# Attention by whole tiles in plain fp32 instead of half tiles in stacked, split fp32

## What was changed

Attention goes by whole tiles of eight heads. q and k stay plain fp32, four heads in partitions 0 to 39 and four in partitions 64 to 103; the state lies in the same two groups. The matmuls of own outputs are cut in two tiles of 64 columns, those of the state's outputs in two groups of rows times two of columns, those of the state's sums in two groups of columns. The splits of q, k and the state and the transfers that stack them are gone. Exponentials and the weighing of scores work on 1024 columns at once after the first two tiles, whose halves are handled one by one. Scaling by the root mean square moves from ScalarE to VectorE, its epsilon is a column of y, and one small VectorE operation per tile goes. The masks are loaded once a head group and spread by engines, the gates are loaded in two pieces, `k_sb` and `y` have two buffers. The buffers are laid out in another order, with a filler of 68 values a partition, so that those of the dense products start at one place mod 512.

```diff
-HALF_AT = dict(zip([0, 1, 2, 3, 4, 5, 6, 7, 9, 11, 13, 14, 15, 16, 17, 18, 19, 20, 21, 23, 25, 26],
-                   range(FIRST, HALVES + 2)))
+WEIGH_AT = {1: 2, 3: 3, 5: 4, 8: 5, 11: 6, 14: 7, 17: 8, 20: 9, 23: 10, 26: 11}
+COMBINE_AT = {u + 1: t for u, t in WEIGH_AT.items()}
+TURN_AT = {u + 2: t for u, t in WEIGH_AT.items()}
...
+        sb("to_line", [P, TO_LINE])
+        x_hi = sb("x_hi", [P, 3, B * S], F32R)
+        x_lo = sb("x_lo", [P, 3, B * S], F32R)
...
+            def load_qk(t):
+
+                need(sp, att_out, t - 2)
                 for i in range(2):
...
-            def spread_qk(j):
-
-                (m, i), st = group_of(j), qk_st[j % 4]
-                mine = slice(D * i, D * i + D)
-                sp.wait_ge(qk_split, m + 1)
-                if j >= FIRST + 4:
-                    sp.wait_ge(att_out, j - 3)
-                for part, (q, k) in enumerate(((0, 2), (0, 3), (1, 2))):
-                    sp.dma_start(st[D * part:D * part + D].bitcast(F32),
-                                 qk_parts[mine, q:k + 1:k - q].bitcast(F32)).then_inc(spread_in[j % 4], 16)
+                    sp.dma_start(qk[t % 3][HALF * i:HALF * i + D], qk1[2 * t + i]).then_inc(qk_in[t % 3], 16)
...
+            def exponential(t):
+
+                act.wait_ge(arg_done, 2 * t + 2)
+                act.wait_ge(att_out, t - 1)
+                nc.scalar.activation(prob[t % 2][:].rearrange("p h s -> p (h s)"), inter_ps, ACT.Exp).then_inc(exp_done, 2)
...
+            def scores(t):
+
+                both = qk[t % 3]
+                pe.wait_ge(qk_in[t % 3], 32 * (t // 3 + 1))
+                if t >= B:
+                    pe.wait_ge(exp_done, 2 * t + 2)
                 for h in range(HG):
                     for i in range(2):
...
+                        mine = slice(HALF * i, HALF * i + D)
+                        mm = pe.matmul(s_ps(t)[:, i, L * h:L * h + L], both[mine, 1, h], both[mine, 0, h],
+                                       start=True, stop=True)
+                mm.then_inc(s_done, 1)
+
+            def own_outputs(t, g):
+
+                pe.wait_ge(p_done, 2 * t + g + 1)
+                pe.wait_ge(v_in[t % 2], 16 * (t // 2 + 1))
+                for h in range(HG * g, HG * g + HG):
+                    for m in range(2):
+                        mine = slice(HALF * m, HALF * m + HALF)
+                        mm = pe.matmul(pv_ps(t)[mine, 0, DV * h:DV * h + DV], prob[t % 2][:, h, mine],
+                                       v_sb[t % 2][:, h], start=True, stop=True)
+                return mm
+
+            def state_outputs(t):
+
+                pe.wait_ge(state_done, updated(t - B))
                 for h in range(HG):
-                    mm = pe.matmul(s_ps(j)[:, L * h:L * h + L], st[:, 1, h], st[:, 0, h], start=True, stop=True)
...
+                    for i in range(2):
+                        rows_i = slice(HALF * i, HALF * i + D)
+                        at = inter_at[i] + DV * h
+                        for m in range(2):
+                            mine = slice(HALF * m, HALF * m + HALF)
+                            mm = pe.matmul(inter_ps[mine, at:at + DV], qk[t % 3][rows_i, 0, h, mine],
+                                           state[t % B][rows_i, h], start=True, stop=True)
+                return mm
...
             for u in range(UNITS):
-                slot = HALF_AT.get(u, -1)
-                t, g = slot // 2, slot % 2
                 gate_products(u)
-                if 0 <= slot < HALVES:
-                    exponents(slot)
-                if FIRST < slot <= HALVES:
-                    outputs(slot - 1)
-                if u in HALF_AT and g == 0 and t <= NT - B:
-                    state_sums(t - 1)
+                if u in WEIGH_AT:
+                    later_exponents(WEIGH_AT[u])
+                if u in COMBINE_AT:
+                    t = COMBINE_AT[u]
+                    if t < NT - B:
+                        state_sums(t)
+                    own_outputs(t, 0)
+                    own_outputs(t, 1)
+                    state_outputs(t).then_inc(att_out, 1)
                 value_products(u)
-                if 0 <= slot < HALVES:
-                    scores(slot)
+                if u in WEIGH_AT:
+                    scores(WEIGH_AT[u])
```

More of the change, by code:

```diff
@@ L32 @@
 LOWEST = -1e30
-HALVES = 2 * NT
-FIRST = 4
+DM_ROOT = float(np.sqrt(DM))
+EPS_ROOT = float(np.sqrt(DM * 1e-6))
+TO_LINE = 68
+TILE_BEFORE_COLS = 2
 SPLIT = 7
@@ L59 @@
 C_SEL = P + 3
-C_END = C_SEL + 2 * B * HG
+C_END = C_SEL + B * H
 HALF_L = L // 2
+HALF = 64
 PARTS = [(0, 1), (1, 2), (2, CH)]
@@ L64, with part_of @@
 ROWS = 2 * GATES
-GROUP = 3
 EARLY = 7
-SQUARES = {2 * t + 2: t for t in range(2, NT)}
-TURNS = {2 * t + 3: t for t in range(2, NT)}
-WARM_START, WARM_ROWS, WARM_SLOT, WARM_TURN = 12, 4, 2, 8
+KEPT = HALF + D
+WARM_START, WARM_ROWS, WARM_TURN = 12, 4, 6
 def updated(t):
     return min(t + 1, NT - B)
[L78 to L95, removed]
+def part_of(t):
+    c = t // B
     return min(p for p in range(len(PARTS)) if c < PARTS[p][1])
@@ L150, in build @@
             c_diag = sb("c_diag", [B * H, CH, B, H], F32, rows)
-            ones = sb("ones", [B * H, D], F32, rows)
-            qk_early = [sb(f"qk_early{n}", [P, 2, HG, L], F32, rows) for n in range(2)]
+            ones = sb("ones", [B * H, P], F32, rows)
         wgv += [sb(f"gv_split{f}", [P, 2, 5, P], F32R) for f in range(EARLY, NF)]
@@ L188, in build @@
-            state = [sba(f"state{b}", [D, H, DV]) for b in range(B)]
-            s_lo = [sba(f"s_lo{b}", [D, H, DV], F32R) for b in range(B)]
-            s_st = [sba(f"s_st{b}", [D3, H, DV], F32R) for b in range(B)]
+            state = [sba(f"state{b}", [P, HG, DV]) for b in range(B)]
+            faded = sba("faded", [P, HG, DV])
         wo[1] += [sb(f"wo2_split{f}", [P, 2 * DM], F32R) for f in range(NF)]
         y_out = [sb(f"y_out{m}", [P, TB]) for m in range(2)]
-        g_ps, v_ps, y_ps = bank[0], bank[1], bank[2:5]
@@ L196, in build @@
[L196 to L206, removed]
@@ L207, in build @@
-        qk_in = sem("qk_in")
-        early_in = [sem(f"early_in{n}") for n in range(2)]
-        spread_in = [sem(f"spread_in{i}") for i in range(4)]
+        heads = lambda x: x[:, 0:DM].rearrange("p (h d) -> p h d", h=H)
+        g_ps, v_ps, y_ps = gv_bank[:, 0], gv_bank[:, 1], (y_bank[:, 0], y_bank[:, 1], tail_bank[:, 0])
+        arg_ps = lambda t: (gv_bank, att_bank)[t] if t < B else att_bank
+        s_ps = lambda t: (y_bank, tail_bank)[t] if t < B else att_bank
+        pv_ps = arg_ps
+        own_ps = lambda t: pv_ps(t)[:, 0, 0:H * DV].rearrange("p (h d) -> p h d", h=H)
@@ new lines, in build @@
+        inter_at = (H * DV, 512)
+        inter_ps = att_bank[:].rearrange("p b n -> p (b n)")
+        state_at = lambda t: 0 if t == 1 else HG * DV
+        xt_ps = lambda t: y_bank[:, 0] if t == 0 else tail_bank[:, 1]
+        cols_ps = lambda p: tail_bank[:, 0] if p == 0 else tail_bank[:, 1]
+        gates_in, gates_rest, consts_in, masks_in, gains_in = (
+            sem(n) for n in ("gates_in", "gates_rest", "consts_in", "masks_in", "gains_in"))
+        qk_in = [sem(f"qk_in{n}") for n in range(3)]
@@ L210, in build @@
+        k_in = [sem(f"k_in{p}") for p in range(2)]
         v_in = [sem(f"v_in{p}") for p in range(2)]
@@ L336, in _ @@
                     load_wo(n)
-                if u not in HALF_AT:
-                    continue
-                slot = HALF_AT[u]
-                t, g = slot // 2, slot % 2
-                if g == 1 and t + 1 < NT:
-                    load_v(t + 1)
-                    load_gate(t + 1)
-                if g == 1 and (slot - 3) // 2 < NT - B:
-                    spread_state((slot - 3) // 2)
-                if g == 0 and t < NT:
-                    load_k(t)
-                if slot + 3 < HALVES:
-                    spread_qk(slot + 3)
-                    m, i = group_of(slot + 3)
-                    if i == 0 and FIRST + GROUP * (m + 1) < HALVES:
-                        load_group(m + 1)
+                if u == -1:
+                    for t in range(B):
+                        load_qk(t + 3)
+                        load_v(t + 2)
+                        load_gate(t + 2)
+                        load_k(t + 2)
+                if u in COMBINE_AT:
+                    t = COMBINE_AT[u]
+                    if t + 3 < NT:
+                        load_qk(t + 3)
+                    if t + 2 < NT:
+                        load_v(t + 2)
+                        load_gate(t + 2)
+                        load_k(t + 2)
             for n in range(B1 - B0):
@@ L365, in _ @@
             nc.gpsimd.memset(ones[:], 1.0).then_inc(setup_pool, 1)
+            for p in range(2):
+                nc.gpsimd.memset(y[p][:, DM:DM + 1], EPS_ROOT).then_inc(setup_pool, 1)
             def less_m(p):
@@ L697, in _ @@
                     round_wo(n)
-                if u in HALF_AT and g == 1 and t < NT:
-                    gate_tanh(t)
```

(129 more changed lines are left out.)

576 lines of the change are left out of this document (209 added, 367 removed).

## The program it belongs to

```python
# mLSTM attention, B, H, S, D = 2, 8, 768, 40, step by step over S
m_new = maximum(f_gate[t] + m, i_gate[t])
f_stab, i_stab = exp(f_gate[t] + m - m_new), exp(i_gate[t] - m_new)
C = f_stab * C + i_stab * outer(v[t], k[t])
n = f_stab * n + i_stab * k[t]
y[t] = sigmoid(o_gate[t]) * (C @ q[t]) / maximum(abs(n @ q[t]), 1.0)
# then two gated layers over the 1536 tokens of 320 values, d_ff = 1536
x = y / sqrt(mean(y * y) + 1e-6) * rms_g
x = (silu(x @ w_gate) * (x @ w_val)) @ w_out
return (sigmoid(x @ w_gate2) * (x @ w_val2)) @ w_out2
```

## Baseline

| | before |
|---|---|
| time | 531.32 us, median of 2 (529.51 to 533.12) |
| span of the profiled execution | 528.4 us |
| TensorE matmul busy | 497.8 us (94%) |
| VectorE, ScalarE, GpSimd busy | 254.8, 195.7, 90.1 us |
| chain that ended last | PE 78%, DMA 6%, SPq 5%, issue 3%, POOL 3%, DVE 3%, ACT 2% |
| DMA | 36.78 MB, 20149 packets |
| TensorE waits over 2 us, first 260 us | L1104 7.6, L1123 4.1, L1231 2.8, L1179 2.2, L1074 2.1 |

### One profiled run, no edit

How to read it: one execution, slowest core, us unless ns; L and a number is a source line. 1 busy time by engine, 2 the same in 40 slices (tenths; PEclk the granted TensorE clock), 3 DMA queues, 4 the chain that set the end, 5 groups by cost and what they waited for, 6 DMA issues and landing times.

```text
span 528.4 us, 7165 instructions
## 1 busy us (share of the span) xinstructions
PE 497.8 (94%) x2575; PEld 414.7 (78%) x2577; DVE 254.8 (48%) x497; ACT 195.7 (37%) x399; POOL 90.1 (17%) x105
## 2 busy tenths in 40 slices
PE   7978739988999999999999999999999999999996
PEld 4738738988988878888888888888888888888884
DVE  4558984767885565453455455322332222323222
ACT  3544543445554353231554356312221222222212
POOL 3357652425462310000000000000000000000000
PEclk8576966999999999999999999999999999999999
DMA  8238852293844230000022320000000000010001
GB/s 207 77 118 229 218 143 89 87 249 106 228 116 135 89 106 2 1 0 0 14 84 86 123 90 30 1 0 0 1 36 15 0 2 0 21 31 0 1 0 51
DMA packets 20149, 36.78 MB, mean 70 GB/s; under 512 B 2610, under 2 KB 11026, under 8 KB 20114
## 3 DMA queue, kind: packets, MB, share of 16 engines
q1 hardware_dynamic: 19666, 36.05, 24.1%
q10 hardware_dynamic: 448, 0.27, 0.3%
HBM read 23.44 MB, written 1.97 MB: 48 GB/s over the span
## 4 chain that ended last, share of the span: by engine, by line
PE 78%; DMA 6%; SPq 5%; issue 3%; POOL 3%; DVE 3%; ACT 2%; POOLq 0%; ACTq 0%; DVEq 0%
PE bank L1179 47%; PE bank L1231 6%; PE bank L1233 6%; PE bank L1232 6%; SPq L271 3%; PE bank L1133 3%; PE bank L1240 3%; PE bank L1239 3%; DMA qk_st<-qk_parts 2%; POOL qk_parts L414 2%; DMA qk_early<-qk 1%; DMA qk_raw<-qk 1%; PE bank L1139 1%; DMA gv_raw<-wgv 1%; PE bank L1104 1%
## 5 line engine op out<-in xcount | busy, mean ns | idle before, releaser
L1179 PE MATMUL bank<-x_hi,gv_split 128*128 128x512 f32 (+1 forms) x790 | 250.1, 385 | 3.5 <-DVE hid L939 2.2
L1179 PE MATMUL bank<-x_lo,gv_split 128*128 128x512 f32 (+1 forms) x474 | 179.1, 380 | 0.0
L1179 PEld LDWEIGHTS bank<-x_hi,gv_split 128*128 128x128 f32 x790 | 148.3, 193 | 33.2 <-issue 3.9
L1179 PEld LDWEIGHTS bank<-x_lo,gv_split 128*128 128x128 f32 x474 | 91.6, 193 | 16.4
L952 DVE TENSOR_TENSOR hid<-hid,bank 128x512 f32<-128x512 f32 x48 | 33.0, 687 | 137.5 <-PE bank L1179 137.5
L605 ACT ACTIVATE hid_hi<-hid 128x512 fp32r<-128x512 f32 (+1 forms) x79 | 46.8, 592 | 128.5 <-DVE hid L952 93.5
L598 ACT ACTIVATE hid<-bank 128x512 f32<-128x512 f32 (+1 forms) x79 | 43.9, 556 | 110.8 <-PE bank L1179 110.8
L959 DVE TENSOR_TENSOR hid_lo<-hid,hid_hi 128x512 fp32r<-128x512 f32 (+1 forms) x79 | 56.3, 713 | 44.6 <-ACT hid_hi L605 44.1
L1231 PE MATMUL bank<-hid_hi,wo_split 128*128 128x512 f32 (+1 forms) x158 | 60.4, 382 | 3.2 <-DVE hid_lo L959 3.2
L1233 PE MATMUL bank<-hid_hi,wo_split 128*128 128x512 f32 (+1 forms) x158 | 58.9, 373 | 0.0
L1232 PE MATMUL bank<-hid_lo,wo_split 128*128 128x512 f32 (+1 forms) x158 | 58.8, 372 | 0.0
(11 more groups left out here) (113 smaller groups left out, 489.0 us busy)
## 6 DMA issues: line engine op xcount, KB each, us to landing
qk_st<-qk_parts SPq DMA_DIRECT2D x60, 160.0 KB
gv_raw<-wgv SPq DMA_DIRECT2D x24, 384.0 KB, 4.5
wo_raw<-wo SPq DMA_DIRECT2D x24, 160.0 KB, 4.0
qk_raw<-qk SPq DMA_DIRECT2D x6, 480.0 KB, 6.3
v_sb<-v SPq DMA_DIRECT2D x12, 168.0 KB, 5.5
gate<-og SPq DMA_DIRECT2D x12, 160.0 KB, 5.3
k_sb<-k SPq DMA_DIRECT2D x10, 160.0 KB, 4.1
outT<-y_out SPq DMA_DIRECT2D x6, 256.0 KB, 2.0
```

Source lines behind the costliest of these rows:

```text
L1179: mm = pe.matmul(ps[:, 0:size], lhs, rhs, start=(i == 0), stop=(i == len(passes) - 1))
```

## Timing with the edit

Faster: a run takes 4.1% less time than it did.

The kernel after takes 509.19 us (median of 2 runs, 508.55 to 509.84), the kernel before 531.32: a ratio of 0.9592, 95% interval 0.9529 to 0.9656, so 22 us or 4.1% faster. The profiled execution has a span of 506.7 us against 528.4.

The account below looks back on a forecast made before the run. TensorE, busy for 497.8 of 528.4 us, bounds the kernel. 531.3 - 7 (hole) - 10 (half clock) - 4 (start) + 6 (matmuls) = 516, less 8 for closer early units: 508 us, range 493 to 525.

Parts of the forecast that it names:

- The hole: From 69 to 79 us TensorE worked 2.44 us of 10, waiting for a stacked tile; without the transfers, 7 us less.
- the half clock around it: In the 31 and 19 us around the 69 to 79 us wait, 10 us were to be won back.
- loss of 12 us to the half clock: About 25% of the 31 and 19 us around the 69 to 79 us wait, taken as lost: 12 us.
- become full at 50 us: Without the transfers, TensorE's granted clock should be full from about 50 us on.
- The start: Before the early units: copying and splitting of the state goes, so the start becomes shorter by 4 us.
- Cost of the matmuls: Attention on TensorE: more and smaller matmuls add 0.6 us per tile, +6 us over ten tiles.
- the cost of own outputs: Per attention tile: taken as 2 x 1.31 us before, estimated at 2.0 with columns in two tiles side by side.
- the state's outputs: Per attention tile: 0.88 us before, about 1.8 as sixteen plain fp32 matmuls on four quarters.
- The state's sums: Per attention tile: claimed to stay near 1.3 us.
- the scores: Per attention tile, in two groups of rows: about 1.1 us at full clock against 0.82 before.
- strongest rival: Column tiles don't run side by side: 28 us more over ten tiles, 536 us; within 2% had chance 0.17.
- Early units closer by another 8 us: Early units run closer through 9.6 MB less DMA traffic and fewer VectorE operations: another 8 us won.

## Afterwards

### Why the prediction was right, and what in it was not

The forecast was 508 us, in a range of 493 to 525, with 0.77 for faster by over 2%. Measured were 509.2 us, 4.1% faster. That the total is nearly exact is luck: terms that were too small, one with the wrong sign and two that were missing cancelled.

**Main cause.** Two things carry the net gain of 22 us, each tried by a run; the place of the buffers adds about 5 us, and a loss of 16 us stands against them (both below). First, the matmuls of the outputs are cut in column tiles that stand side by side: with undivided columns the new kernel took 527.8 us instead of 508.9, and the gain was all but gone. Second, q and k no longer pass through rounding on ScalarE and splitting on GpSimd, which paced the early units of the kernel before: with loading, rounding and splitting of all but the first group left out of it, it took 523.8 us instead of 531.2. In the profiled executions the kernel after leads by 11.4 us at the start of unit 0 and by 27.2 us at unit 7; it ends 21.7 us ahead. Of the 27.2, undivided columns took back 8.3 (4.2 of them ahead of unit 0; another 13.4 went between units 7 and 28), and leaving out the later splits gave 7.8. The other 11 or so, the copies into the stacks among them, were not isolated by a run, and the two figures need not add up, as they were measured in different kernels.

**The hole (forecast: 7 us, and 10 of the half clock around it).** Right in place, and in size for this stretch: 15.9 us between units 0 and 7 for 17. TensorE's idle time there fell by 7.0 us, and what the half clock costs, by (1 - clock) times the length, from about 14 to 6 us (an estimate from the rows of the two stretches). But not all of it is the removal of the split: that gave 7.8 us by itself, and undivided columns in the new kernel took 4.1 back in the same units. In the chain of waits the split of the next group stood on GpSimd behind a copy of a q/k part, and behind the split the exponents' operand, for which TensorE waited from 69 to 79 us. The forecast's loss of 12 us to the half clock is a little high by its own rows: 31 us at 0.81 and 19 at 0.76 make 10.4. The clock did not become full at 50 us, as it had it: from 50 us to unit 7 it was 0.87, and it dropped again behind later waits.

**The start (4 us).** Too small: 11.4 us in this profile, 9.3 to 9.7 in those of three other kernels with the same start. The forecast looked for it in the state's copies and splits; 4.2 us of it are the columns. With undivided ones unit 0 of the new kernel started at 33.8 us instead of 29.6: the own outputs of the first two tiles then took 3.27 and 3.29 us at a granted clock of 0.50, instead of 1.87 at 0.50 and 1.23 at 1.00. In the kernel before, those of the four halves took 7.2 us in all. Two other single causes were tried and neither is it: scores of the second tile behind the first exponents in the old kernel changed nothing (ratio 1.0024, 0.9991 to 1.0056), and the exponents of the second tile in turns with the outputs in the new one moved unit 0 by 0.5 us. The rest of the lead, about 5 us, is only argued from the traces: the first exponents run at 8.1 instead of 11.3 us, with the masks ready sooner; four halves with a buffer each; and no second normalisation held up by the split (VectorE's first operation of it took 2.27 us beside the split of 2.34 us, and 0.17 where the split came later). Only this last wait was removed by a run, together with two others, and all three gave 2.4 us.

**Cost of the matmuls (+6 us).** The sign was wrong, and the step that failed was taking the cost of own outputs, 2 x 1.31 us a tile, for that at full clock. That row was granted 0.66; at full clock it is 2 x 0.82. With 64 columns side by side it became 0.93 and not 2.0, and the state's outputs 0.65 and not 1.8. The state's sums, forecast to stay near 1.3, fell from 0.74 to 0.44, and the scores rose from 0.8 to 1.09, as forecast. A tile costs 3.11 us for 4.04 before, over ten tiles 9 us less instead of 6 more. The forecast named the loss of the side-by-side columns as its strongest rival and priced it at 28 us; with undivided columns the kernel lost about 18 (own outputs 1.91 us a tile, the state's 1.02). On this the Trainium skill, in TensorEngine Tiling (Array Packing), Key Properties, says that different tiles can load weights and multiply in parallel. The trace fits that: 16 half-width matmuls of own outputs took 0.93 us, 8 full ones 1.91. It doesn't show it alone, as a half-width matmul also has half the weights to load.

**Early units closer by another 8 us (less traffic, less for VectorE).** Not seen as a term of its own. VectorE's share of the stretch even rose, from 77% (49.95 of 64.57 us) to 86% (42.01 of 48.72), and its whole busy time is the same, 254.7 us for 254.8.

**Missing: the scaling on VectorE.** The forecast did not price the move of the scaling by rstd from ScalarE to VectorE. From unit 7 to unit 28 the kernel after is slower than the kernel before by 11.8 us, although its attention matmuls cost less. VectorE's scalings, 0.37 and 0.24 us by themselves, took up to 2.02 and 1.89 us beside GpSimd's weighing of v and spreading of the logs, TensorE waited 10.8 us for them in five places, and the granted clock of the stretch was 0.95. With the scaling back on ScalarE the kernel took 493.0 us, 16 us less. The Trainium skill, SBUF — State Buffer, section "SBUF: two separate sides", has the rule: VectorE in a 2-port mode and GpSimd take a shared pair of ports by an exclusive lock for a whole instruction, and the other blocks fully. The trace agrees: the two scalings end 0.18 and 0.04 us after the GpSimd operations beside them. By this rule the danger is visible in the order of GpSimd's operations, where the weighing of v and the spreading of the logs, 0.75 and 1.98 us, follow within about a microsecond of the root that the scaling waits for.

**Missing: the place of the buffers.** The forecast gave it no price. Sixteen gate and value products fell from 3.74 to 3.63 us and a unit from 5.56 to 5.44. With x put at another place mod 512 than the weights the 3.73 came back and the kernel took 514.3 us, about 5 more; with all of them shifted together by 128 bytes it took 508.9 with 3.63. So it is their place relative to each other. It makes nearly all of the 6.3 us that the kernel after gains from unit 28 on: 288.2 us before, 281.9 after, 287.7 with the place undone.

The sum as measured by the profiles: 11.4 + 15.9 - 11.8 + 6.3 = 21.7 us (rounded), where the forecast had 4 + 17 + 8 - 6 = 23. Other profiles of this start have the lead at unit 7 between 21.7 and 27.9 us, so the split between the first two terms and the third is good to some us.

### What to carry to other kernels

Before a row prices a term, look at the granted clock of that row: the same outputs read 1.56 us at 0.50, 1.31 at 0.66 and 0.82 at full clock. Lay two traces side by side by the start of each unit of work: a gain of 22 us here was 27 won, 12 given back and 6 won, and the part given back held the next improvement, 16 us, in two short operations on an engine that stood beside a busy GpSimd. When a preparation chain paces a stream, look at it before the stream's start: with the start 2.4 us shorter and the split of q and k 5 us later, the kernel before was 0.9% slower.

### What the runs showed of the hardware

- A scaling on VectorE (fp32, from SBUF to SBUF, one tensor input) that is slowed beside a GpSimd operation is not slowed a little, it ends with it: 128x64 elements took 0.24 us alone and up to 1.89 us beside. Of the twenty scalings from tile 2 on eleven were slowed, and each ended 0.04 to 0.19 us after a GpSimd operation. Where the first scaling kept its length (0.37 and 0.39 us at 50.9 and 65.9 us), GpSimd's fading of the state beside it took 0.98 and 0.66 us, against 0.46 at its shortest.
- Dividing the stationary columns of a plain fp32 matmul with 42 moving columns in two tiles gave more than a factor of two: 32 instructions of 64 columns in 0.93 us (29 ns each) against 16 of 128 in 1.91 us (119 ns each). The same undivided instructions took 102 ns each in the kernel before (8 in 0.82 us). Neither was explained.
- Moving operand and weights at one place mod 512: 0.227 us a product of 512 columns (3.63 for 16); at different places 0.233 to 0.234 (3.73 and 3.74). The absolute place, tried at two, made no difference.
- The granted clock fell after the idle time, not in it: in the kernel after TensorE was nearly idle from about 166 to 168.6 us at 1.00. Fully busy again it kept 1.00 to 170 us, then had 0.74 to 171 and 0.50 to 173, and 1.00 from 174 on.

```profile
166.00:167.00 1.00, 0.11 (x1) 0.00 (x0) 0.40 (x1) 0.57 (x2) 0.00 (x0) 1.00 0.00 0
167.00:168.00 1.00, 0.00 (x0) 0.00 (x0) 0.91 (x2) 1.00 (x3) 0.00 (x0) 1.00 0.00 0
...
171.00:172.00 1.00, 1.00 (x4) 0.80 (x3) 0.68 (x2) 0.00 (x0) 0.00 (x0) 0.50 0.00 0
```
